# A gated scan in two halves, its rows copied in groups of up to three tiles, and a quarter of the next chunk's transposes moved between two groups

**Profile.** How to read it: one execution, slowest core, us unless ns; L and a number is a source line. 1 busy time by engine, 2 the same in 40 slices (tenths; PEclk the granted TensorE clock), 3 DMA queues, 4 the chain that set the end, 5 groups by cost and what they waited for, 6 DMA issues and landing times. The chain is left out here.

```text
span 1425.9 us, 28367 instructions
## 1 busy us (share of the span) xinstructions
PE 1269.4 (89%) x9349; PEld 1186.7 (83%) x9351; DVE 830.0 (58%) x2239; ACT 719.3 (50%) x1323; POOL 462.8 (32%) x581
## 2 busy tenths in 40 slices
PE   4665656897699999999999999599999999999997
PEld 3655655685399999999999999399999999999996
DVE  5778777777756656665666666344355345335332
ACT  5545643465156766666676666144344344334332
POOL 2345340000144444444444444122222222223222
PEclk8778786656899999999999999799999999999999
DMA  6557643120122222232212221533123232111111
GB/s 221 183 180 227 197 146 100 60 89 31 36 72 91 73 70 73 75 104 74 76 68 75 75 74 43 151 104 102 44 73 102 68 103 86 60 44 39 44 44 44
DMA packets 81201, 129.14 MB, mean 91 GB/s; under 512 B 7974, under 2 KB 63919, under 8 KB 81104
## 3 DMA queue, kind: packets, MB, share of 16 engines
q1 hardware_dynamic: 61360, 73.04, 15.8%
q0 software_dynamic: 18656, 53.81, 11.8%
q10 hardware_dynamic: 1088, 1.06, 0.3%
HBM read 94.61 MB, written 35.10 MB: 91 GB/s over the span
## 5 line engine op out<-in xcount | busy, mean ns | idle before, releaser
L976 PE MATMUL ps<-xTh,w1h 128*128 128x256 f32 x1312 | 375.9, 286 | 4.2 <-issue 2.7
L980 PE MATMUL ps<-xTl,w1h 128*128 128x256 f32 x1312 | 372.4, 284 | 0.2 <-DVE xTl L1517 0.2
L977 PE MATMUL ps<-xTh,w1l 128*128 128x256 f32 x1312 | 372.1, 284 | 0.0
L1586 DVE SCALAR_TENSOR_TENSOR hidl<-ps,hidh 128x512 fp32r<-128x512 f32 x328 | 225.9, 691 | 226.7 <-ACT hidh L696 224.5
L696 ACT ACTIVATE hidh<-ps 128x512 fp32r<-128x512 f32 x328 | 195.3, 595 | 249.4 <-PE ps L980 249.4
L976 PEld LDWEIGHTS ps<-xTh,w1h 128*128 128x128 f32 x1312 | 251.9, 192 | 5.3 <-issue 3.1
L977 PEld LDWEIGHTS ps<-xTh,w1l 128*128 128x128 f32 x1312 | 252.3, 192 | 1.7
L980 PEld LDWEIGHTS ps<-xTl,w1h 128*128 128x128 f32 x1312 | 252.3, 192 | 0.6 <-DVE xTl L1517 0.4
L1013 PE MATMUL ps<-w2hl,hidh 128*128 128x512 f32 x672 | 239.0, 399 | 0.0
L997 PE MATMUL ps<-w2hl,hidh 128*128 128x264 f32 x640 | 185.1, 289 | 0.0
L999 PE MATMUL ps<-w2hl,hidl 128*128 128x264 f32 x640 | 182.1, 284 | 0.0
(11 more groups left out here) (281 smaller groups left out, 2281.8 us busy)
## 6 DMA issues: line engine op xcount, KB each, us to landing
w1st<-in_moe_w_dram SPq DMA_DIRECT2D x20, 1024.0 KB, 5.2
w2st<-in_moe_w_dram SPq DMA_DIRECT2D x19, 1024.0 KB, 5.4
xrow<-y_rows POOLq DMA_DIRECT2D x44, 258.0 KB, 3.1
arena<-in_r_gate_dram SPq DMA_DIRECT2D x19, 512.0 KB, 4.3
arena<-in_i_gate_dram SPq DMA_DIRECT2D x19, 512.0 KB, 5.5
arena<-in_x_dram SPq DMA_DIRECT2D x19, 512.0 KB, 6.3
h_rows<-w2st POOLq DMA_DIRECT2D x19, 512.0 KB, 3.7
out_dram<-yout,oi POOLq DMA_INDIRECT x86
```

What stands on the lines that cost most here:

```text
L976: pe.matmul(o, wh, xTh[:, hf, :], start=(hf == 0), stop=False)
L977: pe.matmul(o, wl, xTh[:, hf, :], start=False, stop=False)
L980: mm = pe.matmul(o, wh, xTl[:, hf, :], start=False, stop=(hf == HB - 1))
L1586: dve.scalar_tensor_tensor(out=hidl[:, 2 * fp:2 * fp + 2, :].rearrange("p c t -> p (c t)"), in0=bank(fp), scalar=0.0, in1=hidh[:, 2 * fp:2 ...
```

**Old kernel.**

| | us |
|---|---|
| median of three runs (1426.54 to 1428.54) | 1427.37 |
| the profiled execution, by its own timer | 1427.51 |
| its span from the first to the last instruction | 1425.9 |
| PE busy in the span | 1269.4 |
| DVE busy in the span | 830.0 |
| ACT busy in the span | 719.3 |
| POOL busy in the span | 462.8 |

**Reference program.**

```
B, S, D = 2, 5056, 256
sig_r = 1 / (1 + exp(-r_gate));  sig_i = 1 / (1 + exp(-i_gate))
a_t = exp(8.0 * sig_r * log(sigmoid(a_param)))        # decay, per token and channel
norm = sqrt(max(1 - a_t * a_t, 1e-6))
x_gated = norm * sig_i * x
for t in range(S):
    h = a_t[:, t] * h + x_gated[:, t]
    y[:, t] = h
logits = y.reshape(B * S, D) @ moe_w_gate             # routes the first layer of experts
...                                                   # routing, 8 experts; then the second layer
```

**Change tried.** On ScalarE, the squares come from GpSimd: a load is now a `half` with both channel halves' Tanh, Tanh, Exp, and then two Square activations. On VectorE the two bounds of a load become one instruction over both halves. The gates stand otherwise: both gates of load 0 between the two scans, both gates of load 1 behind the second scan. The rows are turned back half by half: a half of a chunk gives groups of 3, 3 and 2 tiles (`row_groups`, six groups a chunk), three products of 136 columns in a bank, and one copy takes a whole group with its logits to `rowbuf`, which is enlarged to hold them. A group needs the scan of its own half only. One addition per chunk (`logits`) makes the logits from the two halves in `rowbuf`. GpSimd is left with the stores: one per half and chunk, eight tiles by 128 channels. On TensorE unit (0,0) of the next chunk stands between the fourth and the fifth row group. `later_constants` runs ahead of stage 0's gates.

```diff
@@ gpsimd: squares gone, one store per half @@
-            def store_rows(s, j, n):
-                pool.wait_ge(row_copied, CHUNK * s + LOAD * j + n)
-                pool.dma_start(h_rows[ds(s * CW + j * LW, n * P), :].rearrange("(t p) d -> p t d", p=P),
-                               rowbuf[:, j, 0:n, :]).then_inc(rows_stored[j], 16)
+            def store_rows(s, tiles):
+                for hf in range(HB):
+                    pool.wait_ge(row_copied, GROUPS * s + GROUPS // HB * (hf + 1) + 2)
+                    pool.dma_start(h_rows[ds(s * CW, tiles * P), hf * P:(hf + 1) * P].rearrange(
+                        "(t p) c -> p t c", p=P), rowbuf[:, 0:tiles, hf, 0:P]).then_inc(rows_stored[hf], 16)
@@ scalar @@
+                for hf in range(HB):
+                    act.wait_ge(decay_done, u(hf) + 1)
+                    act.activation(q_sb[:, par, hf, c0:c0 + w], a_sb[:, par, hf, c0:c0 + w], ACT.Square
+                                   ).then_inc(square_done, 1)
@@ tensor @@
+            def rows_and_logits(s, tiles, first, last):
+
+                for g, (hf, t0, n) in enumerate(row_groups(tiles)[first:last], first):
+                    pe.wait_ge(row_copied, GROUPS * s + g + 1)
+                    pe.wait_ge(scan_done, 2 * s + 3 + hf)
+                    for t in range(n):
+                        mm = pe.matmul(bank(6 + g % 2)[:, t * RW:(t + 1) * RW],
+                                       h_sb[:, hf, (t0 + t) * P:(t0 + t + 1) * P], turn_gate[:, hf, :],
                                        start=True, stop=True)
                     mm.then_inc(row_T, 1)
 
             def stage(s, par, tiles):
+                (j0, n0), (j1, n1) = loads(tiles)
+                turn_inputs(s, j0, n0, 1)
+                for hf in range(HB):
+                    turn_inputs(s, j1, n1, hf)
+                if not (isinstance(s, int) and s == 0):
+                    rows_and_logits(s - 1, CHUNK, 0, GROUPS - 2)
+                if not (isinstance(s, int) and s == NS - 1):
+                    turn_inputs(s + 1, 0, LOAD, 0)
+                if not (isinstance(s, int) and s == 0):
+                    rows_and_logits(s - 1, CHUNK, GROUPS - 2, GROUPS)
+
+            turn_inputs(0, 0, LOAD, 0)
@@ vector @@
+                    if t0 == 0 and not (isinstance(s, int) and s == 0):
+                        dve.wait_ge(logits_made, s)
+                        dve.wait_ge(rows_stored[hf], 16 * s)
+                    dve.tensor_copy(rowbuf[:, t0:t0 + n, hf, :],
+                                    bank(6 + g % 2)[:, 0:n * RW].rearrange("p (t c) -> p t c", c=RW)
+                                    ).then_inc(row_copied, 1)
...
+                    scan_half(s - 1, 1 - par, CHUNK, 0)
                 for hf in range(HB):
+                    gate(s, par, j0, n0, hf)
                 if earlier:
+                    scan_half(s - 1, 1 - par, CHUNK, 1)
+                for hf in range(HB):
+                    gate(s, par, j1, n1, hf)
+                bound(s, par, j0, n0)
+                if earlier:
+                    copy_rows(s - 1, CHUNK, 0, 1)
+                bound(s, par, j1, n1)
+                if earlier:
+                    copy_rows(s - 1, CHUNK, 1, GROUPS)
+                    logits(s - 1, CHUNK)
```

More of the change, by code:

```diff
@@ L359, in gated_scan_two_moes, with row_groups @@
         tiles_of = [min(CHUNK, NT - CHUNK * s) for s in range(NS)]
+        def row_groups(tiles):
+            return [(hf, t, min(3, tiles - t)) for hf in range(HB) for t in range(0, tiles, 3)]
+        GROUPS = len(row_groups(CHUNK))
+        assert all(len(row_groups(t)) == GROUPS for t in tiles_of)
         def units_before(s):
@@ L412, in load_folds @@
                     if i == 1:
-                        for j in range(2):
-                            sp.wait_ge(rows_stored[j], 16 * sum(len(loads(t)) > j for t in tiles_of))
+                        sp.wait_ge(logits_made, NS)
+                        for hf in range(HB):
+                            sp.wait_ge(rows_stored[hf], 16 * NS)
                     elif i > 1:
@@ L632, in stage @@
                 for j, n in loads(tiles):
-                    for hf in range(HB):
-                        unit(s, par, j, n, hf)
+                    half(s, par, j, n)
                 w = tiles * P
-                act.wait_ge(q_done, units_before(s) + HB * len(loads(tiles)))
+                act.wait_ge(q_done, 2 * (s + 1))
                 act.activation(q_sb[:, par, :, 0:w], q_sb[:, par, :, 0:w], ACT.Sqrt, scale=-0.25
@@ L795, in turn_inputs, with keep_busy @@
                     mm.then_inc(done, 1)
-            def rows_and_logits(s, first, last):
-                pe.wait_ge(scan_done, 2 * s + 4)
-                for t in range(first, last):
-                    pe.wait_ge(row_free, CHUNK * s + t + 1)
-                    for hf in range(HB):
-                        mm = pe.matmul(bank(6 + t % 2)[:, hf * (P + E):(hf + 1) * (P + E)],
-                                       h_sb[:, hf, t * P:(t + 1) * P], turn_gate[:, hf, :],
+            ones4 = onesb[:, :].unsqueeze(1).to_broadcast([P, 4, P])
+            def keep_busy(products, b=4):
+                for _ in range(products):
+                    pe.matmul(bank(b).rearrange("p (k c) -> p k c", k=4), onesb[:, :], ones4, start=True, stop=True)
+            def rows_and_logits(s, tiles, first, last):
[5 more added lines that the diff above has]
+                                       h_sb[:, hf, (t0 + t) * P:(t0 + t + 1) * P], turn_gate[:, hf, :],
                                        start=True, stop=True)
@@ L808, in stage @@
             def stage(s, par, tiles):
-                units = [(j, n, hf) for j, n in loads(tiles) for hf in range(HB)]
-                earlier = not (isinstance(s, int) and s == 0)
-                for k, unit in enumerate(units):
-                    turn_inputs(s, *unit)
-                    if earlier and k == max(len(units) - 2, HB - 1):
-                        rows_and_logits(s - 1, 0, LOAD)
-                if earlier:
-                    rows_and_logits(s - 1, LOAD, CHUNK)
+                (j0, n0), (j1, n1) = loads(tiles)
+                turn_inputs(s, j0, n0, 1)
+                for hf in range(HB):
+                    turn_inputs(s, j1, n1, hf)
[3 more added lines that the diff above has]
+                    turn_inputs(s + 1, 0, LOAD, 0)
+                if not (isinstance(s, int) and s == 0):
+                    rows_and_logits(s - 1, CHUNK, GROUPS - 2, GROUPS)
+            turn_inputs(0, 0, LOAD, 0)
             chunks(pe, stage)
-            rows_and_logits(NS - 1, 0, tiles_of[-1])
+            rows_and_logits(NS - 1, tiles_of[-1], 0, GROUPS)
             def turn_keys(src, b):
@@ L833, in turn_mine @@
                 return mm
-            ones4 = onesb[:, :].unsqueeze(1).to_broadcast([P, 4, P])
-            def keep_busy(products, b=4):
-                for _ in range(products):
-                    pe.matmul(bank(b).rearrange("p (k c) -> p k c", k=4), onesb[:, :], ones4, start=True, stop=True)
             keep_busy(8)
@@ L1167, in scan_input @@
                 dve.wait_ge(n_done, s + 1)
-                dve.wait_ge(x_free, units_before(s) + HB * len(loads(tiles)) + 2)
+                dve.wait_ge(x_free, units_before(s + 1) + 2)
                 dve.tensor_tensor(gx_sb[:, par, :, 0:w], gx_sb[:, par, :, 0:w], q_sb[:, par, :, 0:w],
```

102 lines of the change are left out of this document (38 added, 64 removed).

**Outcome.** Faster: a run takes 3.1% less time than it did.

| | before | after |
|---|---|---|
| median of the runs, us (range) | 1427.57 (1426.54 to 1428.54) | 1383.78 (1381.18 to 1383.86) |
| profiled execution, us (span) | 1427.51 (1425.9) | 1383.73 (1382.3) |
| first `scan_input` starts | 29.43 | 24.98 |
| mean of the nine intervals between `scan_input`s | 20.45 | 16.47 |
| last `scan_input` to the end of the last logits | 13.28 | 10.76 |

Before and after were each timed in four runs. The ratio of after to before is 0.9689, with an interval of 0.9672 to 0.9706: 43.8 us less by the medians, and 1383.78 us where 1385 was forecast. The trace puts 42.8 of them ahead of the end of the last logits; what follows takes as long as before, within 1 us.

A forecast was written before the change was run, and what follows sets the result against it. It took the loop as a chain through four engines, closed by TensorE's order. First `scan_input` 24.9, nine stages of 16.8 less 1.5, tail 10.0 gave 184.6 against 226.8: 42.2 less, 1385 us, range 1373 to 1406.

The forecast's parts named there:

- The stage: One scan stage played through on all engines: 16.8 us, 13.3 of VectorE work and 3.5 of waits on TensorE.
- VectorE's work: VectorE's instructions per stage sum to 14.65 us; overlap of instructions takes 1.3 off, leaving 13.3.
- Prices: Per instruction, from trace rows: scan 2.32 us, copy of three tiles 0.57, wide bound 0.7, ScalarE square 0.6.
- The clock: TensorE, idle about 4 us before x of unit (1,0), resumes slow; full clock is back for group 1, about 11.2 us.
- rival (a): TensorE's clock stays full: stage of 16.0 us, 7 us less in all, 1378; chance 0.13.
- (b): TensorE's clock stays low all stage, as if transposes did not lift it: stage of 20.3 us, 1415.6; chance 0.11.
- Loads and stores: Both loads hidden, the second with little to spare; half-chunk stores land in 3.7 to 7.4 us, hidden at either end.
- rival (c): Loads come too late: load of j = 1 lands 2 us late each stage, stage 18.8 us, 1403; chance 0.13.
- the stores (d): Stores in 512-byte pieces fall behind and hold VectorE's copies: slower, 1450 at 22 us a store; chance 0.03.
- Head and tail: Earlier constants start the first `scan_input` at about 24.9, 4.5 us gained; last `scan_input` to logits 10.0 us, 3.3 gained.
- The sum: End of the last logits: 24.9 + 9 x 16.8 - 1.5 + 10.0 = 184.6 us against 226.8, 42.2 less.

The follow-up runs named there:

- the first experiment: Kernel after with the moved unit of transposes put back behind the last row group: 1372.01 us, ratio 0.9616 to the kernel before.
- the last experiment: Kernel after with the moved unit put back and, on VectorE, copy 1 ahead of bound 1: 1370.2 us, ratio 0.9607 to the kernel before.

**Why the prediction was right, by its own steps.**

**The stage.** Forecast 16.8 us; the eight stages with a moved unit take 134.07 us (24.98 to 159.05), 16.76 each. (The six in the middle take 17.0; the first, 15.84, and the eighth, 16.23, bring the mean down.) Played through against the stage above, from its start: scan 0 at 2.73 (forecast 2.45), gates at 5.0 (4.7), scan 1 at 6.17 (5.9), second gate of load 1 at 9.5 (8.8), group 0 copied from 10.83 (10.8), bound 1 ended 12.01 (12.0), Sqrt 12.22 to 14.13 (12.1 to 14.0), group 3 copied by 14.2 (14.1), moved unit 13.42 to 14.89 (13.3 to 14.7), last copy ended 16.56 (16.6), logits from 16.72 (done 16.8). Two things were missed: 0.30 us ahead of the scan, which waits for the mask to be written, and 0.40 for x of unit (1,1). Neither moved the end: together they took up the 0.7 us that VectorE was to wait ahead of the copy of group 0, so bound 0 came later and the copy did not. VectorE's work was forecast as 13.3 us and its waits as 3.5; they are 13.85 and 3.1, so the two errors cancel in part.

**Prices.** Scan 2.35 (2.32), copy of a group 0.58 (0.57), wide bound 0.69 (0.7), logits 0.23 (0.2), square on ScalarE 0.63 (0.6). The copy came from a straight line through two shapes that read PSUM, the scan from one of 896 columns; the bound and the square were set between two rows that enclose them, and the logits' 0.2 was a guess from a small reduction.

**The clock.** It was slow on resuming and back 5 us later, as forecast; neither rival (a) nor (b) happened as a whole. The first stage of the nine comes nearest to (a): after a gap of 1.98 us it was back sooner, and the stage took 15.84. Rival (b) rested on transposes that don't lift the clock. TensorE's row and windows early in the kernel after, where nothing but 32 transposes runs, answer to the earlier trace rows:

```profile
21.96 6.30 PE L797 MATMUL ps<-ident,arena 128*128 128x128 f32 x32 [4.50 <-DMA arena<-in_x_dram]
```

```profile
26.00:27.00 1.00, 1.00 (x7) 0.97 (x6) 1.00 (x1) 0.99 (x3) 0.00 (x0) 0.50 0.00 0
27.00:28.00 1.00, 1.00 (x10) 1.00 (x8) 0.97 (x2) 1.00 (x3) 0.00 (x0) 0.85 0.00 0
28.00:29.00 1.00, 0.26 (x3) 0.02 (x1) 1.00 (x1) 1.00 (x4) 0.00 (x0) 1.00 0.34 26
```

The clock rises from 0.50 to 1.00 in them. The Trainium skill (TensorE: Matmul & The Clock Gate, Part 4: PE-mode transpose) says that the full clock does not engage for transposes; here it did, and the measurement decides. (The page speaks of a transpose mode and gives its figures for bf16; these are products of float32 by the identity, which the profile lists as MATMUL.)

**Loads and stores.** From the first `scan_input` on TensorE waits for a load once, 1.55 us before 42.83; rival (c) did not happen, and the stores (d) never made anyone wait.

**Head and tail.** The first `scan_input` at 24.98 (24.9); the constants put back cost 4.1 there. The last stage, without a moved unit, took 14.15 where 15.3 was forecast: 1.5 us was taken off for the unit, and 2.6 went, since its chunk has seven tiles (12 transposes in 2.82 where others have 16 in 3.67) and no mask stands ahead of its scan. The tail took 10.76 where 10.0 was forecast: copy 1 had to wait 0.78 us for group 1, turned at half clock, and ended 7.95 us into the tail instead of 7.2; what follows is late by that much. The sum came to 183.96 against 184.6; these two terms were off by -1.15 and +0.76 and nearly cancel. That the sum fits to 0.6 us is in part luck; that the stage fits to 0.2 us is not, since its events fall where they were forecast, most of them within 0.3 us.

**What was argued and not shown.** The prediction laid the old stage to unit (1,1) on TensorE's list and treated the squares as a side effect. The runs show two causes of like size, 13.0 and 16.5 us, and of the first only 3.8 us come when the order changes on TensorE's list alone (two lists of the three were not tried). The forecast held because the new stage was played through on all engines, and the account of the old one was not a term of the sum. How the remaining 24 us divide was not fully separated: the group size is worth 5 to 8, the constants 4 to 6, and the wide bounds and the order of scans and gates have no run of their own.

**What to carry to other kernels.**

Play the new loop through on every engine's list, with each instruction priced from a row of its shape: that gave the stage to 0.2 us here, although the account of the old loop had missed one of its two causes. An instruction that is moved to fill an engine's idle time must stand behind the last thing that another engine waits for, not merely in a stretch where its own engine is free: the moved unit filled idle time and cost 11 us. Work that stands late on one engine's list may stand late on the others' lists too: here reordering one list of three gave 3.8 us, and reordering all three 13.0.

**What the runs showed of the hardware.**

- GpSimd beside VectorE on SBUF: a square of 128x512 takes 1.05 us alone and 2.22 beside a scan; a mask of two columns on VectorE grows from 0.22 to 1.00 us, a scan from 2.35 to 2.82, a wide bound from 0.69 to 1.43. In the pairs read, the instruction that started second paid and the other kept its time. The same squares on ScalarE take 0.63 each, and VectorE's instructions keep their short times.
- Spare products kept the clock at 1.00 over the gap and lost it later: with 14 and with 12 of them the kernels were 5.3 and 7.4 us slower than without. Where in the stage the clock is slow counts as well as how long: with the 14 products the mean clock of the traced execution rose from 0.927 to 0.944, and the time rose too.
- After gaps of 1.95, 2.96 and 2.47 us TensorE resumed at the full clock in the first experiment, after 2.60 and 2.97 at the slow one. In the last experiment it was full after 3.08 and 3.23 and slow after 2.60 and 2.96, and in the kernel after it resumed slow behind all nine gaps, of 1.98 to 4.72. The gap alone does not decide it.
- A store of 512 KB landed in 4.1 to 5.6 us at the median in the kernels with 512-byte pieces and in 3.4 to 4.8 in those with 1024-byte pieces; the ranges overlap.
